# Splitting the first expert's weights on GpSimd instead of VectorE, behind the last group of an MLP

### What is the reference?

```python
# x: (1536, 512), from the attention
h = x @ w_in                                   # w_in (512, 2048)
g = np.maximum(h, 0.0) + alpha * np.minimum(h, 0.0)
x = g @ w_out                                  # (2048, 512)
# mixture of experts
logits = x @ w_gate + modality_bias[modality_id]
e_idx = np.argmax(logits, axis=1)
gate_w = softmax(logits)[np.arange(N), e_idx]
for e in range(8):
    mask = e_idx == e
    h = np.maximum(x[mask] @ w1[e], 0.0)       # w1[e] (512, 1024)
    out[mask] = gate_w[mask, None] * (h @ w2[e])   # w2[e] (1024, 512)
```

### Which lines change?

The eight low parts of the first expert are written by GpSimd, in its program between the last low part of the MLP's weights and the wait for `sources_ready`, each behind the same count of `e_high`. VectorE's program has them no more. Its last group was straight code behind a loop of two passes; it is now the third pass of that loop. The function `split_low` stays for the later experts, defined further down.

```diff
--- before.py
+++ after.py
@@ -717,6 +717,11 @@
                                         bass.IndirectOffsetOnAxis(ap=src_i[:, t:t + 1], axis=0)
                                         ).then_inc(x_gathered, 16)
 
+            for kc in range(KC):
+
+                pool.wait_ge(e_high, kc + 1)
+                pool.tensor_tensor(exp_w(0, kc, 1), stage[:, kc].rearrange("p (m f) -> p m f", m=2),
+                                   exp_w(0, kc, 0).bitcast(F32), ALU.subtract).then_inc(e_low, 1)
             pool.wait_ge(sources_ready, 1)
             pool.wait_ge(x2_stored, 16 * NG + 16)
             gather(0)
@@ -936,18 +941,11 @@
             start = count[0]
             per_group = FC * 3 + ROUTE
 
-            def split_low(o, kc):
-                dve.wait_ge(e_high, o * KC + kc + 1)
-                tt(exp_w(o, kc, 1), stage[:, kc].rearrange("p (m f) -> p m f", m=2), exp_w(o, kc, 0).bitcast(F32),
-                   ALU.subtract).then_inc(e_low, 1)
-
-            def group(g, first=False, last=False):
+            def group(g, first=False):
                 loop[0], count[0] = g * per_group, start
                 for j in range(AHEAD if first else 0, FC):
                     hidden(g * FC + j, order0[j] if first else j, banks[j % 2][:, 0:GW],
                            h_act[:, j % 2], h_h[:, j % 2], h_l[:, j % 2])
-                    if last and 6 <= j < 6 + KC:
-                        split_low(0, j - 6)
                     if not first:
                         if j == 8:
                             choose(g - 1)
@@ -996,9 +994,8 @@
                 dve.reciprocal(tiles_of(gate, g), lsum[:]).then_inc(gates_ready, 1)
 
             group(0, first=True)
-            with dve.Fori(1, NG - 1) as g:
+            with dve.Fori(1, NG) as g:
                 group(g)
-            group(NG - 1, last=True)
             loop[0], count[0] = 0, start + NG * per_group
 
             def places(i0, i1):
@@ -1064,6 +1061,11 @@
             tt(dst_i[:], dst_f[:], slot(1), ALU.add).then_inc(tables_ready, 1)
             dve.wait_ge(slots_ready, 2)
             dve.tensor_copy(slot_gate[:], wide[0][:, 0:NW]).then_inc(tables_ready, 1)
+
+            def split_low(o, kc):
+                dve.wait_ge(e_high, o * KC + kc + 1)
+                tt(exp_w(o, kc, 1), stage[:, kc].rearrange("p (m f) -> p m f", m=2), exp_w(o, kc, 0).bitcast(F32),
+                   ALU.subtract).then_inc(e_low, 1)
 
             def gathered_low(t):
                 dve.wait_ge(xg_high, t + 1)
```

### What does the profiler show before the change?

How to read it: one execution, slowest core, us unless ns; L and a number is a source line. 1 busy time by engine, 2 the same in 40 slices (tenths; PEclk the granted TensorE clock), 3 DMA queues, 4 the chain that set the end, 5 groups by cost and what they waited for, 6 DMA issues and landing times.

```text
span 633.7 us, 10793 instructions
## 1 busy us (share of the span) xinstructions
PE 594.9 (94%) x3338; PEld 498.2 (79%) x3339; DVE 325.9 (51%) x804; ACT 188.7 (30%) x437; POOL 124.7 (20%) x201
## 2 busy tenths in 40 slices
PE   7899998899999999999999999768999999999994
PEld 3777777698989998899989999666777777777773
DVE  3777889588544454535553586346222128621211
ACT  3888887342010000100000220206222137521121
POOL 5354453997000000000000000010111111111110
PEclk9999999999999999999999999659999999999998
DMA  8776642463010000800010000119501108111110
GB/s 158 148 155 104 137 115 87 119 184 99 1 50 1 1 1 1 304 10 0 0 50 0 0 1 1 50 55 375 183 33 50 33 33 258 60 50 33 33 50 13
DMA packets 76588, 48.10 MB, mean 76 GB/s; under 512 B 54799, under 2 KB 62991, under 8 KB 76560
## 3 DMA queue, kind: packets, MB, share of 16 engines
q1 hardware_dynamic: 72336, 40.03, 23.1%
q0 software_dynamic: 2480, 7.34, 3.5%
q10 hardware_dynamic: 1744, 0.39, 0.3%
HBM read 41.46 MB, written 7.08 MB: 77 GB/s over the span
## 4 chain that ended last, share of the span: by engine, by line
PE 82%; DVE 8%; issue 4%; ACT 2%; DMA 2%; POOL 1%; DVEq 1%; SPq 0%; ACTq 0%; POOLq 0%
PE wide L1124 12%; PE wide L1126 11%; PE wide L1125 11%; PE bank L1124 10%; PE bank L1126 10%; PE bank L1125 10%; PE wide L1112 8%; PE bank L1185 3%; PE wide L1165 3%; PE wide L1286 2%; DVE h_l L822 1%; DVE t_sc L868 1%; DMA stage<-in_moe_w 1%; DVE h_act L819 1%; PE bank L1177 1%
## 5 line engine op out<-in xcount | busy, mean ns | idle before, releaser
L819 DVE TENSOR_SCALAR h_act<-bank,alpha_sb 128x384 f32<-128x384 f32 x62 | 38.3, 618 | 111.9 <-PE bank L1126 111.9
L1124 PE MATMUL bank<-x_hl,wts 128*128 (+1 forms) x248 | 85.3, 344 | 0.0
L1126 PE MATMUL bank<-x_hl,wts 128*128 (+1 forms) x248 | 83.5, 337 | 0.0
L1125 PE MATMUL bank<-x_hl,wts 128*128 (+1 forms) x248 | 83.3, 336 | 0.0
L1124 PE MATMUL wide<-wts,h_h 128*128 128x512 f32 x192 | 75.8, 395 | 4.5 <-DVE h_l L822 4.0
L1126 PE MATMUL wide<-wts,h_l 128*128 128x512 f32 x192 | 75.8, 395 | 0.0
L716 POOL DMA_INDIRECT xg<-x_scratch,src_i x16 | 16.7, 1043 | 300.0 <-DVE src_i L1062 265.2
L1125 PE MATMUL wide<-wts,h_h 128*128 128x512 f32 x192 | 75.7, 394 | 0.0
L1124 PE MATMUL wide<-wts,hg_h 128*128 x120 | 51.4, 428 | 6.1 <-DVE hg_l L1082 6.1
L1082 DVE TENSOR_TENSOR hg_l<-wide,hg_h 128x512 fp32r<-128x512 f32 x30 | 20.7, 691 | 65.5 <-ACT hg_h L580 48.9
L1124 PE MATMUL bank<-wts,xg_h 128*128 x120 | 49.3, 411 | 1.7 <-DVE xg_l L1070 1.7
(11 more groups left out here) (199 smaller groups left out, 1018.1 us busy)
## 6 DMA issues: line engine op xcount, KB each, us to landing
stage<-in_moe_w SPq DMA_DIRECT2D x32, 512.0 KB, 6.9
ring<-in_moe_w_in SPq DMA_DIRECT2D x16, 256.0 KB, 2.8
ring<-in_moe_w_out SPq DMA_DIRECT2D x16, 256.0 KB, 2.8
v_raw<-in_v SPq DMA_DIRECT2D x16, 192.0 KB, 3.0
x_scratch<-x2row SPq DMA_DIRECT2D x4, 768.0 KB, 3.6
k_raw<-in_k SPq DMA_DIRECT2D x14, 192.0 KB, 3.4
q_raw<-in_q SPq DMA_DIRECT2D x14, 192.0 KB, 3.9
v_win<-in_v SPq DMA_DIRECT2D x16, 120.0 KB, 2.9
```

Source lines behind the costliest of these rows:

```text
L819: link(ts(h, acc, 0.0, alpha_sb[:, j:j + 1], ALU.min, ALU.mult))
L1124: pe.matmul(acc, lhs[0], rhs[0], start=start, stop=False)
L1125: pe.matmul(acc, lhs[0], rhs[1], start=False, stop=False)
L1126: return pe.matmul(acc, lhs[1], rhs[0], start=False, stop=stop)
```

### How fast was the old version?

| what | value |
| --- | --- |
| median of 3 runs | 635.5 us (633.41, 635.5, 635.9) |
| profiled execution's own time, span of its profile | 635.5 us, 633.7 us |
| mean granted TensorE clock | 0.974 |
| TensorE matmul busy | 594.9 us, 94% |
| VectorE busy | 325.9 us, 51% |
| ScalarE busy | 188.7 us, 30% |
| GpSimd busy | 124.7 us, 20% |
| the chain that ended last | PE 82%, DVE 8% |

### What was predicted before the run?

The prediction took TensorE to bound group 3 of the MLP, where the change acts. With 0 removed from the path and 0 to 1 us added, it expected 635.4 us, range 633.2 to 637.6 us.

### What happened to the run time?

Run time went up by 0.69%.

| | before | after |
| --- | --- | --- |
| median of 20 runs each | 633.66 us (630.97 to 637.43) | 637.78 us (635.98 to 642.9) |
| ratio to before, 95% interval | | 1.0069 (1.0050 to 1.0089) |
| profiled execution, its span | 635.5 us, 633.7 us | 639.88 us, 638.1 us |
| mean granted TensorE clock | 0.974 | 0.971 |

The change makes the kernel slower by 0.7%, 4.1 us by the medians. In the profiled executions, one of each kernel, all of it arises in group 3 of the MLP, in the stretch in which GpSimd now works. Two marks bound this stretch in every trace: the start of the activation of chunk 6 (the `h_act` instruction with 2.90 us idle before it), and the first `over` instruction of the routing, which waits for TensorE's last matmul of the MLP. Before it is 399.04 - 354.82 = 44.22 us, after it is 403.28 - 354.54 = 48.74 us: 4.5 us more.

What follows compares the result with a forecast made beforehand.

Steps and rivals of the forecast that it cites:

- the size of the contention: VectorE's chain in MLP group 3: cast 0.97 and low part 1.53 us beside GpSimd, chain 3.8 us, under 4.19 us.
- the prediction's own estimate of 2.8 us: GpSimd in MLP group 3: one 128x1024 subtract takes 2.8 us, eight take 22.6 us.
- The way to the other side: MLP group 3: 1,024-wide GpSimd operations hold VectorE longer, about five chunks miss by 1 us each, 641 us; chance of slower 0.09.
- the eight splits of 1.22 us: VectorE in MLP group 3: the splits, 9.8 us in all, are hidden; removing them shortens no TensorE wait, 0 removed.
- The loop's third pass: VectorE's last MLP group, looped in place of straight code: costs an instruction fetch at most, away from its end.
- forecast 377: GpSimd's low parts should end near 377 us, 40 us before the first gather at about 419 us.
- The wait of up to 0.7 us: TensorE might wait 0.7 us where chunk 8's routing operations, about 1.5 us, fall between two slow VectorE chains.

### Why was the prediction wrong?

It forecast 635.4 us (633.2 to 637.6 us) and no change, with 0.09 for slower. The kernel took 637.78 us, 0.7% more than before. The forecast set out from a median of three, 635.5 us, and over 20 runs the kernel before took 633.66 us; so where no change was forecast, 4.1 us came, though the time lies just 0.2 us beyond the range.

**The main cause.** GpSimd's 128x1024 subtracts, 2.5 us each, hold VectorE off for up to 2.1 us at a time. Beside them the cast of the activation takes up to 2.0 us in place of 0.36, and its low part 2.6 us in place of 0.56. VectorE's chain of a chunk (activation, cast, low part) then takes 4.7 to 5.9 us, TensorE's own work for a chunk is 4.19 us in most places, and so it waits: 2.4 us in two waits, and behind the longer one its clock was granted at half for 3.5 us. The last group of the MLP, from its chunk 6 to its end, took 48.74 us in place of 44.22. What shows it: with the very same GpSimd work cut into instructions of 512 columns, the low part took 1.5 us, TensorE waited 0.2 us at most, as it did before the change, and the kernel was back at the time before (ratio 0.9993, 0.9969 to 1.0017). With GpSimd's work all but taken away the ratio was 0.9975 (0.9950 to 1.0000). With the long instructions but VectorE's loop as before the change, it was 1.0080 (1.0040 to 1.0119).

**The step that failed: the size of the contention.** The prediction took what the MLP's first group shows while GpSimd subtracts there, cast 0.97 and low part 1.53 us, and summed 0.62 + 0.56 + 0.97 + 1.53 + gaps = 3.8 us, under 4.19 us. It treated these as the price of a busy GpSimd. They were the price of GpSimd instructions of 512 columns, 1.4 us long; the change issues instructions of 1,024 columns. Measured over the three lengths (medians of GpSimd's duration; the low part as it is beside such instructions):

| GpSimd instruction | its duration | VectorE's low part | last group from chunk 6 to its end |
| --- | --- | --- | --- |
| 128x8 | 0.2 us | 0.56 us | 44.17 us |
| 128x256 | 0.74 us | 0.96 us | 44.21 us |
| 128x512 | 1.39 us | 1.52 us | 44.14 us |
| 128x1024 | 2.49 us | 2.61 us | 48.74 us |

The low part takes GpSimd's duration plus 0.1 to 0.2 us. The kernel before had the evidence. In its first group the low part, 1.51 to 1.53 us each time that GpSimd subtracted, was as long as one GpSimd instruction (1.41 us) plus 0.1 us, which hints at being held for an instruction rather than at a shared rate. The cast went up to 1.46 us there. And TensorE did wait:

```profile
114.72 1.07 DVE L821 CAST h_h<-h_act 128x384 fp32r<-128x384 f32 x1
115.82 1.51 DVE L822 TENSOR_TENSOR h_l<-h_act,h_h 128x384 fp32r<-128x384 f32 x1
...
117.47 0.47 PE L1124 MATMUL wide<-wts,h_h 128*128 128x512 f32 x1 [1.20 <-DVE h_l L822]
...
125.21 0.47 PE L1124 MATMUL wide<-wts,h_h 128*128 128x512 f32 x1 [1.26 <-DVE h_l L822]
```

With 0.36 and 0.56 us in place of 1.07 and 1.51 us the first of these low parts would have been done at 115.7 us, 0.6 us before TensorE was free for it. With the prediction's own estimate of 2.8 us for the long ones the low part would have been 2.9 us and the chain 0.62 + 0.56 + 0.36 + 2.9 + gaps = 4.5 us with a cast that isn't held at all, over the 4.19 us.

The Trainium skill names such a lock on its page "SBUF — State Buffer", in the section "SBUF: two separate sides": VectorE and GpSimd share one pair of ports as an exclusive lock, held for the whole instruction, and VectorE's instructions with two SBUF inputs (against a GpSimd instruction that reads SBUF), or in a mode with two ports, are those that meet it. The traces agree with it, as far as they show which instructions are held and for how long. The low part (two SBUF inputs) went to 2.6 us and the cast to 2.0 us, while the two activation steps, which read the matmul's PSUM bank, kept 0.60 to 0.62 and 0.56 us throughout. The cast has a single SBUF input, and no run here shows in which mode it works; that it meets the lock by its mode is not shown.

**The way to the other side was the right one.** The prediction named longer holds by the 1,024-wide instructions and gave 641 us for them, five chunks at 1 us each. Four chunks were slow, two of which made TensorE wait, and a third did so where the clock held. The mechanism was this one; it was given too little chance, and its price, 5.6 us over the forecast, was somewhat above the 4.1 us measured.

**The clock was left out.** No term of the sum foresaw that a wait of TensorE can cost more than itself. Behind 1.77 us of idle time it ran for about 3.5 us at a granted 0.5, which lost 1.7 us. With 1.69 us of idle time in the run that had the loop as before, the clock stayed at 1.00. Most of the loss is there without the fall: that run's stretch was 3.75 us longer than before, and 0.8 us shorter than that of the change. The fall costs that much less than its 1.7 us because TensorE, being slow, no longer met the late low part of the chunk behind, for which it waited 0.69 us in the other run (1.0 us with the slow first matmul behind the wait).

**What held.** Taking the eight splits of 1.22 us off VectorE gave nothing: with GpSimd's work gone as well, the stretch was 44.17 us against 44.22. The loop's third pass cost nothing. GpSimd took 2.5 us for a chunk where 2.8 were estimated, and ended at 379.5 us (forecast 377), long before its first gather, now at 423 us. The wait of up to 0.7 us that was thought possible for the routing operations of chunk 8 didn't come, as they fell into a pause of GpSimd between 364.0 and 369.5 us.

### What carries over to other kernels?

Before work goes to an idle GpSimd, look at VectorE's chain beside it: in this kernel its subtract with two SBUF inputs and its cast from SBUF to SBUF were each held until GpSimd changed instructions, so the price was set by the length of a GpSimd instruction and not by GpSimd's busy share. Price the subtract at the duration of one GpSimd instruction plus 0.2 us. Price the cast by its phase: between 0.36 and 1.5 us beside instructions of 1.4 us, between 0.36 and 2.0 us beside those of 2.5 us. Then compare the chain with the time the consumer leaves. One whole GpSimd instruction for each of the two is an upper bound only: beside instructions of 1.39 us it gives 2.2 + 2 * 1.39 = 5.0 us, and the chain took 3.8 us. If the work has to be there, cut it: instructions of half the length cost GpSimd 10% more busy time here (21.9 against 20.0 us) and took the whole loss away, but moving the hidden work off VectorE won nothing here in any of the forms that were run.

### What was not expected of the hardware?

- A cut of GpSimd's instructions to half, and so 16 dispatches in place of 8, is cheap: 1.39 us for 512 columns against 2.49 us for 1,024.
- One idle stretch of TensorE of 1.77 us in otherwise full work was followed by a granted clock of 0.50, which began about a microsecond after TensorE was at work again and lasted about 3.5 us. A like stretch of 1.69 us, in the run with VectorE's loop as before, was followed by no fall, nor were the two of 1.20 and 1.26 us in the first group of the kernel before (granted clock 1.00 from 116 to 130 us). What tells them apart wasn't settled.
